# Moving the copy of the attention output ahead of the copy of the turned probabilities on ScalarE

**Profile.** How to read it: one execution, slowest core, us unless ns; L and a number is a source line. 1 busy time by engine, 2 the same in 40 slices (tenths; PEclk the granted TensorE clock), 3 DMA queues, 4 the chain that set the end, 5 groups by cost and what they waited for, 6 DMA issues and landing times.

```text
span 492.2 us, 7826 instructions
## 1 busy us (share of the span) xinstructions
PE 480.5 (98%) x2742; PEld 388.0 (79%) x2742; DVE 285.6 (58%) x673; ACT 249.7 (51%) x539; POOL 109.1 (22%) x134
## 2 busy tenths in 40 slices
PE   7899998999999999999999999999999999999997
PEld 4667766788888888888888888888888888888885
DVE  6788784468756444443454344335487666666651
ACT  4899994543344344434434443344356555455431
POOL 4776765089995000000000000000000000000000
PEclk9999999999999999999999999999999999999999
DMA  6665765530000000000000000000000000000001
GB/s 200 219 208 205 267 228 174 192 153 0 0 0 0 1 0 1 0 0 0 0 1 0 0 0 0 1 0 1 0 1 21 23 21 21 21 21 21 21 31 54
DMA packets 11578, 25.97 MB, mean 53 GB/s; under 512 B 3360, under 2 KB 5664, under 8 KB 11296
## 3 DMA queue, kind: packets, MB, share of 16 engines
q1 hardware_dynamic: 11552, 25.64, 14.7%
HBM read 22.48 MB, written 3.15 MB: 52 GB/s over the span
## 4 chain that ended last, share of the span: by engine, by line
PE 93%; DVE 3%; ACT 2%; issue 1%; POOL 1%
PE ps L1043 27%; PE ps L1058 27%; PE ps L1093 13%; PE ps L1072 13%; PE ps L926 4%; PE ps L971 3%; PE ps L935 2%; PE ps L1079 2%; DVE probs L695 2%; PE ps L981 1%; ACT probs L501 1%; POOL probs L425 1%; PE ps L1100 1%; DVE x_lo L720 0%; ACT pt_sb L510 0%
## 5 line engine op out<-in xcount | busy, mean ns | idle before, releaser
L557 ACT ACTIVATE ps<-ps 128x512 f32<-128x512 f32 x48 | 27.9, 582 | 141.4 <-PE ps L1043 141.4
L808 DVE CAST act_hi<-act_sq 128x512 fp32r<-128x512 f32 x48 | 21.7, 451 | 126.9 <-ACT act_sq L562 124.1
L1043 PE MATMUL ps<-x_hi,w_in_hi 128*128 128x512 f32 x192 | 75.2, 392 | 0.2 <-issue 0.2
L1043 PE MATMUL ps<-x_hi,w_in_lo 128*128 128x512 f32 x192 | 74.8, 389 | 0.0
L1043 PE MATMUL ps<-x_lo,w_in_hi 128*128 128x512 f32 x192 | 74.7, 389 | 0.0
L1058 PE MATMUL ps<-act_hi,w_out_hi 128*128 128x512 f32 x192 | 74.7, 389 | 0.0
L1058 PE MATMUL ps<-act_hi,w_out_lo 128*128 128x512 f32 x192 | 74.7, 389 | 0.0
L1058 PE MATMUL ps<-act_lo,w_out_hi 128*128 128x512 f32 x192 | 74.7, 389 | 0.0
L425 POOL TENSOR_TENSOR probs<-probs,row_inv 128x512 f32<-128x512 f32 (+1 forms) x48 | 45.7, 973 | 21.7 <-DVE row_inv L708 21.7
L501 ACT ACTIVATE probs<-probs,neg_max 128x272 f32<-128x272 f32 (+2 forms) x96 | 46.8, 493 | 6.3 <-DVE neg_max L695 6.3
L1043 PEld LDWEIGHTS ps<-x_hi,w_in_hi 128*128 128x128 f32 x192 | 36.0, 187 | 9.0 <-issue 1.6
(11 more groups left out here) (97 smaller groups left out, 832.6 us busy)
## 6 DMA issues: line engine op xcount, KB each, us to landing
w_in_raw<-in_w_in SPq DMA_DIRECT2D x8, 512.0 KB, 3.6
w_out_raw<-in_w_out SPq DMA_DIRECT2D x8, 512.0 KB, 4.5
v_sb<-in_v SPq DMA_DIRECT2D x16, 192.0 KB, 3.5
out<-out_sb SPq DMA_DIRECT2D x12, 256.0 KB, 2.0
k_sb<-in_k_t SPq DMA_DIRECT2D x7, 408.0 KB, 6.7
q_sb<-in_q_t SPq DMA_DIRECT2D x7, 384.0 KB, 5.3
w_in_raw<-in_w_in SPq DMA_DIRECT2D x1, 2048.0 KB, 8.1
w_out_raw<-in_w_out SPq DMA_DIRECT2D x1, 2048.0 KB, 12.6
```

The costliest lines, as they stand in the source:

```text
L557: nc.scalar.activation(ps[:, H_BANK + u, :], ps[:, H_BANK + u, :], ACT.Relu).then_inc(relu_done, 1)
L808: dve.tensor_copy(act_hi[:, u, :], act_sq[:, u, :]).then_inc(act_hi_done, 1)
L1043: last = mm(ps[:, H_BANK + u, :], w[:, u, c, :], x[:, c, t * TILE1:(t + 1) * TILE1], start=(c == 0 and m == 0), stop=(c == DC - 1 and m == 2))
```

**Old kernel.**

| what | value |
| --- | --- |
| median of 3 runs | 494.61 us (494.38 to 495.52) |
| the profiled execution | 494.38 us, span 492.2 us |
| PE busy | 480.5 us, 98% of the span |
| DVE busy | 285.6 us, 58% |
| ACT busy | 249.7 us, 51% |
| POOL busy | 109.1 us, 22% |
| L501 ACT, exponentials | 96 of 493 ns on average, 46.8 us |

**Reference program.**

```python
def _attn_ref(q, k, v, n_sink, window):
    scores = scale * np.matmul(q, k.transpose(0, 1, 3, 2))
    keep = is_sink | in_window
    scores = np.where(keep, scores, -1000000000.0)
    scores = scores - np.max(scores, axis=-1, keepdims=True)
    a = np.exp(scores)
    a = a / (np.sum(a, axis=-1, keepdims=True) + 1e-09)
    return np.matmul(a, v)

def _moe_ref(x, w_in, w_out):            # 1536 x 512, 512 x 2048, 2048 x 512
    h = np.maximum(x @ w_in, 0.0)
    return h * h @ w_out

def _moe2_ref(x, w_in, w_out, g_ln):     # 1536 x 512, 512 x 1024, 1024 x 512
    h = x @ w_in
    ...                                  # h * softmax(h), layer norm, gain
    return ln @ w_out
```

**Modification.** On ACT, the exponentials of one step are written as one function `exps`, which goes over the blocks of the step's group (blocks 0 and 1, 2 and 3, or 4 and 5), waits for each block's `masked` as before, and signals `exp_done` once at its end. `x_high(p - 1)`, which stood between the first and the second exponential block of step 0, stands ahead of `copy_turned(p, 0)`. No other engine is changed.

```diff
-            def exp_block(p, i):
+            def exps(p, k):
 
                 b = p % 2
-                act.wait_ge(masked, QB * p + i + 1)
-                cols = slice(BAND_AT[i], BAND_AT[i] + BAND_WIDTH[i])
-                for u in range(2):
-                    last = nc.scalar.activation(probs[:, b, u, cols], probs[:, b, u, cols], ACT.Exp, scale=-1.0,
-                                                bias=neg_max[:, b, u, i:i + 1], accum_out=row_sum[:, b, u, i:i + 1])
-                if i % 2 == 1:
-                    last.then_inc(exp_done, 1)
+                for n in GROUPS[k]:
+                    for i in PIECES[n]:
+                        act.wait_ge(masked, QB * p + i + 1)
+                        cols = slice(BAND_AT[i], BAND_AT[i] + BAND_WIDTH[i])
+                        for u in range(2):
+                            last = nc.scalar.activation(probs[:, b, u, cols], probs[:, b, u, cols], ACT.Exp, scale=-1.0,
+                                                        bias=neg_max[:, b, u, i:i + 1], accum_out=row_sum[:, b, u, i:i + 1])
+                last.then_inc(exp_done, 1)
...
             def banded_attention():
-                for i in range(QB):
-                    exp_block(0, i)
+                for ahead in range(NG):
+                    exps(0, ahead)
                 for p in range(PAIRS):
                     for m in range(NG):
+                        if m == 0 and p > 0:
+                            x_high(p - 1)
                         copy_turned(p, m)
                         if p < LAST:
-                            exp_block(p + 1, 2 * m)
-                        if m == 0 and p > 0:
-                            x_high(p - 1)
-                        if p < LAST:
-                            exp_block(p + 1, 2 * m + 1)
+                            exps(p + 1, m)
                     if p == 0:
                         w_in_first(1)
```

**After the run.** New time over old: 1.0055, so slower.

The changed kernel takes 496.86 us (median of 9 runs, 496.13 to 498.29) against 494.48 us for the kernel before (9 runs, 493.85 to 495.52). The ratio is 1.0055, with a 95% interval of 1.0042 to 1.0069: slower by 2.7 us, between 2.1 and 3.4. (The two medians alone would give 2.4 us. All 34 recorded executions of the changed kernel have a median of 497.31 us, 35 executions of the kernel before in the first set of experiments 494.60 us, which is again a ratio of 1.0055.)

What follows compares the result with a forecast made beforehand. The prediction took attention's chain of waits through PE, DVE and, around the accumulator copy, ACT as the bound. Six pairs at 0.5 us plus about 0.4 for the last gave +3.4, 498.0 us, 8 in 10 between 496.2 and 501.0.

Steps and rivals of the forecast that it cites:

- x_high gains no time by going first: On ACT in attention: PE releases x_high at 43.28 us in either order, so neither it nor x_lo gains anything.
- the late exponentials are partly absorbed: On ACT: 1.36 us of work slips behind x_high; DVE's late reading absorbs about 0.85, about 0.5 us goes on.
- PE's late turn costs the same 0.5 us by itself: On PE: the next turn, begun at 44.18 us, must await the copy until about 44.7, also 0.5 us late.
- The number of pairs: In attention: six pairs with exponentials behind them lose 0.5 us each, besides the last pair.
- that of the steady pairs: In attention: the term for pairs with exponentials behind them, 6 x 0.5 us.
- the last pair's: At the end of attention: the last pair loses about 0.4 us.
- The way to no loss: PE and DVE slack absorbs the late copy; only the last pair loses, 494.8 us; chance within 0.2% 0.08, faster 0.04.

**Why the prediction was right, and where its sum was off.**

**The main cause.** The change puts ACT's copy of the attention output (`x_high`) ahead of the copy of the turned probabilities and of a block of exponentials. It waits for PE's last product of the previous pair, and ACT stands idle meanwhile: 1.33 us in a steady pair (one of the middle of the attention), where it was 0.32 us. The copy and two exponentials that used to fill this time now come behind it. With them ACT's part of a pair closes a loop with DVE, POOL and PE that takes 9.37 us, against 8.95 us for a pair before. Five pairs lose 0.42 us each, and the last pair about 0.4 us: 5 x 0.42 + 0.42 = 2.5 us. The measured loss is 2.7 us (2.1 to 3.4). With the change in pairs 2 to 6 alone the kernel lost 2.4 us (1.4 to 3.3; ratio 1.0048), in pair 1 alone nothing (0.9991). TensorE's clock doesn't explain the loss: among the executions with a mean granted clock of 0.999 or more the medians are 496.49 us (13 executions) against 494.20 us before (14), among the others 497.88 us (21) against 495.11 us (21).

**That x_high gains no time by going first: right.** PE's last product releases it in either order. The attention output isn't ready earlier in a steady pair, and the rest that DVE forms from it isn't either.

**That the late exponentials are partly absorbed: right.** The prediction took 1.36 us of work to slip behind `x_high`, 0.85 us of it absorbed by DVE reading the row sums late, 0.5 us passed on. In the trace the second copy of the turned probabilities slipped by 1.25 us against `x_high` (2.99 us behind its start in place of 1.74), and DVE's reading of the sums by 0.42 us: it came 41.38 - 35.75 = 5.63 us after the `x_hi` at 35.75 us, where before it was 48.49 - 43.28 = 5.21 us. Before, DVE's own work since `x_hi` (the rest `x_lo`, masks and a copy) took those 5.21 us, and ACT was done earlier; now ACT is the later of the two. From the row sums to the next `x_hi` both kernels take 3.74 us in the trace, to 0.01 us. So the size of a pair's loss is this 0.42 us.

The Trainium skill, in "ScalarE: Activation LUTs", section "What ACT_TABLE_LOAD costs", puts an activation with a bias pointer at about 280 ns plus 0.833 ns per column; for 128 columns that makes an estimate of 387 ns. The traces agree: 0.39 us before and 0.41 us after for each of the two exponentials that slipped.

**That PE's late turn costs the same 0.5 us by itself: wrong.** The prediction saw that the next turn must wait for the late copy, 0.5 us behind its old time, and counted that as agreement. The turn did slip by 0.51 us (1.41 less 0.90). But with the copy left late and one exponential block moved back into the wait, in pairs 2 to 7, a steady pair took 9.03 us and the kernel lost 0.6 us in place of 2.7. PE makes up most of that slip within the pair. Counted from the start of `x_hi`, its scores still came 0.41 us late there (3.07 us in place of 2.66), but the turn of the next step only 0.13 us (4.09 in place of 3.96): before, PE's weight load had stood idle for 0.51 us ahead of that turn, and DVE's copy of the turned probabilities, which the turn must await, had ended at 47.13 us, 0.11 us ahead of it; with the late copy no such idle time is left. Nor do late exponentials cost by themselves: with only the copy moved back to the front, a pair took 8.95 us and the kernel the time of before (ratio 1.0008, up to 1.0 us over in its interval), though ACT still idled 0.91 us each time. It takes both behind `x_high`. The loop of 9.37 us less the copy's 0.49 is 8.88 us, and less two exponentials at 0.39 is 8.59 us. Either is under the 8.95 us that the pair takes anyway, so that another loop decides: in the first case PE's own work and the way through DVE, at 8.95 us as before, in the second the one from the late copy through PE, at 9.03 us.

**The number of pairs: one too many.** The prediction took six pairs with exponentials behind them, at 0.5 us. The first of them, pair 1, loses nothing: its `x_high` input is ready when ACT gets there, and PE waits for DVE's masks of that pair in either order (0.95 us in the trace of before, 1.94 us with the change in pair 1 alone). So the sum was 6 x 0.5 + 0.4 = 3.4 us where the traces show 5 x 0.42 + 0.42 = 2.5 us and the runs 2.7, and 498.0 us was forecast for a measured 496.86. The mis-sized term is that of the steady pairs, 3.0 us for 2.1; the last pair's, 0.4 us, was right.

**The way to no loss: it didn't happen, but it was close.** The prediction named enough slack in DVE and PE as the way to about 494.8 us. A loop shorter by 0.42 us out of 9.37 would have given it, and one copy less behind the wait (0.49 us) did.

**What stays open.** With the late copy and one exponential block back in the wait, the kernel lost 0.6 us when pairs 2 to 7 had this order, but 1.9 us when pair 1 had it too. In the trace of the latter PE's turn started at 27.87 us right behind that copy, but PE had itself scored until 27.68, so the copy explains 0.2 us at most. The granted clock was between 0.50 and 0.71 from 26 to 34 us there, and the mean clock was 0.997 or less in all 12 executions, where 14 of 35 of the kernel before had 0.999 or more. That this order brings the lower clock about is not shown: in that trace ACT had also waited 1.63 us for a load of feed-forward weights, and DVE's masks, which stand behind DVE's work on these weights, began at 25.17 us where they began at 23.92 us before. With the change in pair 7 alone the kernel was 0.6 us slower than its trace explains. This is within its interval, and its mean clock too was 0.997 or less in 11 of 12 executions, though nothing was changed near the start. So a low clock in most of 12 executions doesn't by itself point to the order.

**What to carry to other kernels.**

An engine that works through its instructions in order is a conveyor: before you move an instruction with a wait to the front, add up the work that it pushes behind the wait, and close the loop of the pair with it. Compare that loop with the one that sets the pace now. Only the excess is paid, per round, so two delays that each fit in the slack can cost something together; one experiment for each half shows this better than any single slipped row.

The Trainium skill says in "Trainium Architecture — The Big Picture", section "Inside one NeuronCore", that each engine has its own instruction stream and that engines meet only through semaphores. The traces agree as far as they go: with no other engine's program changed, PE's turn moved by 0.51 us and DVE's reading of the row sums by 0.42 us against `x_hi`, each standing behind the ACT work that it waits for.

**What the runs showed of the hardware that was not expected.**

The granted clock of PE falls to half for some microseconds near the start in some executions, whatever the order on ACT; of the kernel before 21 of 35 executions had a mean clock under 0.999. In four of the eight traces it fell between 26 and 34 us, after PE had waited for DVE's masks around 24 to 26 us. In two (the change in pair 1 alone, and in pairs 2 to 6 alone) it fell between 8 and 12 us, to 0.52 to 0.63 in stretches of 2 us, and was full from 12 us on. The mean clock of an execution doesn't tell which of the two it was (0.997 in traces of both kinds). Busy time in 2 us stretches of the kernel after (stretch: length, busy (instructions) of PE, PEld, DVE, ACT, POOL, PEclk, DMA share, GB/s):

```profile
26.00:28.00 2.00, 1.77 (x22) 1.16 (x21) 2.00 (x8) 1.00 (x5) 2.00 (x4) 0.69 0.15 41
28.00:30.00 2.00, 2.00 (x10) 0.97 (x8) 1.50 (x7) 2.00 (x8) 1.60 (x6) 0.50 0.50 105
30.00:32.00 2.00, 2.00 (x32) 1.69 (x30) 1.44 (x7) 0.80 (x4) 0.65 (x1) 0.95 1.02 411
```

And of the kernel with the change in pair 1 alone, at the same place:

```profile
26.00:28.00 2.00, 1.77 (x24) 1.10 (x24) 2.00 (x6) 1.23 (x5) 1.96 (x2) 1.00 0.11 27
28.00:30.00 2.00, 1.89 (x18) 1.01 (x16) 1.97 (x10) 2.00 (x8) 1.61 (x7) 1.00 0.62 150
```

PE had waited 1.50 us for the masks in the first and 1.94 us in the second. Over all traces the clock fell there after waits of 1.12, 1.50, 1.70 and 2.56 us and stayed full after 0.61, 0.95, 1.52 and 1.94 us, so the length of that wait alone doesn't decide. At half clock (1.2 in place of 2.4 GHz) eight value products (L970) took 1.90 us from 27.58 us on, where they took 1.05 us in the trace of the kernel before. The dips blur both the total and single traces: the changed kernel's first steady `x_hi` came 35.75 - 34.32 = 1.43 us later than before, though the change in pair 1 costs nothing. A stretch that begins behind the disturbance (53.98 us before, in two other kernels 53.97 and 53.98) repeated to 0.01 us and gave the cause where single executions of one kernel differ by 2 us and more.
